# Attention with experts: v's two halves side by side in one 128-column operand, output halves added, scaling on GpSimd for two heads at once

## What was changed

The unsplit products end one head earlier, so that the split ones cover whole pairs of heads. For those, v's halves of a tile lie side by side (`v_both`, 128 columns), and each of pt_hi and pt_lo is streamed once against both: two matmuls instead of three, with one part of the output in partitions 0 to 63 and the other in 64 to 127. ScalarE copies the upper part to SBUF (`o_sums`), VectorE adds the lower part to it, and GpSimd multiplies two heads' sums with `inv_bc` into `x`. `inv_bc` and its semaphores are doubled.

```diff
-WHOLE = ALONE - 2
+WHOLE = HEADS
...
-        v_hi = sb("v_hi", VCOLS, F32R, place)
-        v_lo = sb("v_lo", VCOLS, F32R, place)
+        v_both = sb("v_both", 2 * VCOLS, F32R, place)
+        v_split_ways = v_both[:, :].rearrange("p (k w d) -> p k w d", k=UNITS, w=2)
+        v_hi, v_lo = v_split_ways[:, :, 0, :], v_split_ways[:, :, 1, :]
...
-        inv_bc = sb("inv_bc", SEQ, stack=place)
+        inv_bc = [sb(f"inv_bc{i}", SEQ, stack=place) for i in range(2)]
+        o_sums = [sb(f"o_sums{i}", SEQ, stack=place) for i in range(2)]
...
+        def pairs_scaled(n):
+            return (n - WHOLE) // 2
+        def x_here(eng, n):
+            for lot in range(2):
+                eng.wait_ge(o_read[lot], n)
+            need(eng, x_scaled, pairs_scaled(n))
...
 (sync)
-                need(sp, x_done[0], n - 1)
-                need(sp, x_done[1], n - 1)
+                if n >= 4:
+                    x_here(sp, (n // 2 - 1) * 2)
...
 (GpSimd)
+            def scale_outputs(m):
+                b, k = divmod(m, HEADS // 2)
+                for lot in range(2):
+                    pool.wait_ge(o_read[lot], 2 * m + 2)
+                for half in range(2):
+                    pool.wait_ge(inv_in[m % 2][half], (m // 2 + 1) * 16)
+                pool.tensor_tensor(x_kt[:, k, b * SEQ:(b + 1) * SEQ], o_sums[m % 2][:, :], inv_bc[m % 2][:, :],
+                                   ALU.mult).then_inc(x_scaled, 1)
...
                 if live(j + 2):
                     q_low(j + 2)
                     k_low(j + 2)
+                if live(j - 3) and j - 3 >= WHOLE and (j - 3) % 2:
+                    scale_outputs((j - 3) // 2)
...
 (ScalarE)
+            def keep_outputs(n):
+                m = n // 2
+                rows = slice(n % 2 * DH, (n % 2 + 1) * DH)
+                need(act, x_scaled, pairs_scaled((m - 1) * 2))
+                act.wait_ge(inv_turned, min(n + 2, NHEAD))
+                if live(n + 3):
+                    act.wait_ge(scores_ready[2], n + 4)
+                for lot, (_, q0, q1) in enumerate(LOTS):
+                    act.wait_ge(o_ready[lot], n + 1)
+                    cols = slice(O_COL[lot], O_COL[lot] + q1 - q0)
+                    act.activation(o_sums[m % 2][rows, q0:q1], o_bank[lot][DH:P, cols], ACT.Copy).then_inc(o_kept[lot], 1)
...
             for j in range(STEPS):
+                if live(j - 3) and j - 3 >= WHOLE:
+                    keep_outputs(j - 3)
                 if live(j - 2):
                     (transposed_whole if j - 2 < WHOLE else transposed_hi)(j - 2)
...
 (VectorE, outputs)
-                dve.wait_ge(inv_in[half], (n // 2 + 1) * 16)
+                if n < WHOLE:
+                    dve.wait_ge(inv_in[m % 2][half], (m // 2 + 1) * 16)
+                else:
+                    for lot in range(2):
+                        dve.wait_ge(o_kept[lot], n + 1 - WHOLE)
...
+                    else:
+                        dve.tensor_tensor(o_sums[m % 2][rows, q0:q1], o_bank[lot][0:DH, cols],
+                                          o_sums[m % 2][rows, q0:q1], ALU.add).then_inc(o_read[lot], 1)
...
 (TensorE, attend)
-                    whole = ((v_raw[n % VBUFS], pt_whole),)
-                    prods = [(vh, ph, kt, at) for kt, at in mine
-                             for vh, ph in (whole if n < WHOLE else
-                                            ((v_hi, pt_hi), (v_lo, pt_hi), (v_hi, pt_lo)))]
-                    for m, (vh, ph, kt, at) in enumerate(prods):
-                        last = pe.matmul(o_bank[lot][0:DH, at0:at0 + ROWS[u]], vh[:, kt * DH:(kt + 1) * DH],
-                                         ph[:, at:at + ROWS[u]], start=m == 0, stop=m == len(prods) - 1)
+                    if n < WHOLE:
+                        prods = [(v_raw[n % VBUFS][:, kt * DH:(kt + 1) * DH], DH, pt_whole, at) for kt, at in mine]
+                    else:
+                        prods = [(v_both[:, kt * P:(kt + 1) * P], P, ph, at) for kt, at in mine for ph in (pt_hi, pt_lo)]
+                    for m, (vt, rows, ph, at) in enumerate(prods):
+                        last = pe.matmul(o_bank[lot][0:rows, at0:at0 + ROWS[u]], vt, ph[:, at:at + ROWS[u]],
+                                         start=m == 0, stop=m == len(prods) - 1)
```

More of the change, by code:

```diff
@@ L222, in attention_experts @@
         bias_in = [sem(f"bias_in{i}") for i in range(2)]
-        inv_in = [sem(f"inv_in{i}") for i in range(2)]
+        inv_in = [[sem(f"inv_in{i}{half}") for half in range(2)] for i in range(2)]
         inv_out = [sem(f"inv_out{i}") for i in range(INV_SLOTS)]
@@ L245, in attention_experts @@
         o_ready = [sem(f"o_ready{j}") for j in range(2)]
-        x_done = [sem(f"x_done{j}") for j in range(2)]
+        o_read = [sem(f"o_read{j}") for j in range(2)]
+        x_scaled = sem("x_scaled")
+        o_kept = [sem(f"o_kept{j}") for j in range(2)]
         dp_in = sem("dp_in")
@@ L397, in keep_x @@
             def keep_x(b):
-                for lot in range(2):
-                    sp.wait_ge(x_done[lot], (b + 1) * HEADS)
+                x_here(sp, (b + 1) * HEADS)
                 cols = slice(b * SEQ, (b + 1) * SEQ)
@@ L451, in load_inv @@
                 sp.wait_ge(inv_out[slot], (n // INV_SLOTS + 1) * 16)
-                need(sp, x_done[0], n - 1)
-                need(sp, x_done[1], n - 1)
-                sp.dma_start(inv_bc[half * DH:(half + 1) * DH, :],
-                             inv_dram[slot:slot + 1, 0:SEQ].to_broadcast([DH, SEQ])).then_inc(inv_in[half], 16)
+                if n >= 4:
+                    x_here(sp, (n // 2 - 1) * 2)
+                sp.dma_start(inv_bc[n // 2 % 2][half * DH:(half + 1) * DH, :],
+                             inv_dram[slot:slot + 1, 0:SEQ].to_broadcast([DH, SEQ])).then_inc(inv_in[n // 2 % 2][half], 16)
             load_qk(0)
@@ L571, in v_split @@
                 need(pool, o_ready[1], n)
-                pool.tensor_tensor(v_hi[:, :], raw[:, :], zero[:, 0:1].to_broadcast([P, VCOLS]), ALU.add)\
+                raw = raw[:, :].rearrange("p (k d) -> p k d", k=UNITS)
+                pool.tensor_tensor(v_hi, raw, zero[:, 0:1].to_broadcast([P, UNITS, DH]), ALU.add)\
                     .then_inc(v_hi_done, 1)
                 pool.wait_ge(v_hi_done, n + 1 - WHOLE)
-                pool.tensor_tensor(v_lo[:, :], raw[:, :], v_hi[:, :].bitcast(F32),
+                pool.tensor_tensor(v_lo, raw, v_hi.bitcast(F32),
                                    ALU.subtract).then_inc(v_lo_done, 1)
+            def scale_outputs(m):
[6 more added lines that the diff above has]
+                                   ALU.mult).then_inc(x_scaled, 1)
             def weights_lo(c):
@@ L621, in group_hi @@
                 if r < GROUPS:
-                    for b in range(2):
-                        act.wait_ge(x_done[b], heads_of(g))
+                    x_here(act, heads_of(g))
                 act.activation(tiled(xg_hi), group_cols(g), ACT.Copy).then_inc(xg_hi_done, 1)
@@ L938, in outputs @@
                 b, h = divmod(n, HEADS)
-                half = n % 2
+                half, m = n % 2, n // 2
                 rows = slice(half * DH, (half + 1) * DH)
-                dve.wait_ge(inv_in[half], (n // 2 + 1) * 16)
+                if n < WHOLE:
[3 more added lines that the diff above has]
+                        dve.wait_ge(o_kept[lot], n + 1 - WHOLE)
                 dve.wait_ge(inv_turned, min(n + 2, NHEAD))
@@ L946, in outputs @@
                     dve.wait_ge(o_ready[lot], n + 1)
-                    dve.tensor_tensor(x_kt[rows, h // 2, b * SEQ + q0:b * SEQ + q1],
-                                      o_bank[lot][0:DH, O_COL[lot]:O_COL[lot] + q1 - q0], inv_bc[rows, q0:q1],
-                                      ALU.mult).then_inc(x_done[lot], 1)
+                    cols = slice(O_COL[lot], O_COL[lot] + q1 - q0)
+                    if n < WHOLE:
+                        dve.tensor_tensor(x_kt[rows, h // 2, b * SEQ + q0:b * SEQ + q1], o_bank[lot][0:DH, cols],
+                                          inv_bc[m % 2][rows, q0:q1], ALU.mult).then_inc(o_read[lot], 1)
+                    else:
+                        dve.tensor_tensor(o_sums[m % 2][rows, q0:q1], o_bank[lot][0:DH, cols],
+                                          o_sums[m % 2][rows, q0:q1], ALU.add).then_inc(o_read[lot], 1)
             def transposed_whole(n):
@@ L1085, in attend @@
                 pe.wait_ge(pt_lo_done[1], n + 1)
-                need(pe, x_done[lot], n)
+                need(pe, o_read[lot], n)
                 units, q0, _ = LOTS[lot]
@@ L1216, in _ @@
                 need(pe, inv_kept, min(j - 1, NHEAD))
-                need(pe, x_done[1], j - 2)
+                need(pe, o_read[1], j - 2)
                 if live(j - 2):
@@ L1241, in _ @@
                         for b in range(2):
-                            pe.wait_ge(x_done[b], NHEAD)
+                            pe.wait_ge(o_read[b], NHEAD)
                     for done in range(TILES) if r == BESIDE else (t,):
```

## The program it belongs to

```python
scores = scale * np.matmul(q, k.transpose(0, 1, 3, 2))
scores = np.where(mask, scores + bias[None], -1000000000.0)   # mask: 0 <= i - j < 128
attn = np.exp(scores - np.max(scores, axis=-1, keepdims=True))
attn = attn / (np.sum(attn, axis=-1, keepdims=True) + 1e-09)
o = np.matmul(attn, v)
x = o.transpose(0, 2, 1, 3).reshape(B * S, H * D)
for e in range(4):
    out += p[:, e:e + 1] * (np.maximum(x @ w1[e], 0.0) @ w2[e])
```

## Where the time went without the edit

| | |
|---|---|
| median of 3 runs | 949.41 us |
| the profiled execution | 947.95 us, span 946.2 us |
| mean granted TensorE clock | 0.996 of full speed |
| busy over the span: TensorE matmul, weight load | 95%, 86% |
| busy over the span: VectorE, ScalarE, GpSimd | 57%, 40% (382.5 us), 24% |
| 125 to 150 us: TensorE, VectorE, ScalarE, GpSimd busy | 25.00, 19.99, 13.17, 13.44 us of 25 |

### Its profile

How to read it: one execution, slowest core, us unless ns; L and a number is a source line. 1 busy time by engine, 2 the same in 40 slices (tenths; PEclk the granted TensorE clock), 3 DMA queues, 4 the chain that set the end, 5 groups by cost and what they waited for, 6 DMA issues and landing times.

```text
span 946.2 us, 14788 instructions
## 1 busy us (share of the span) xinstructions
PE 902.4 (95%) x5239; PEld 816.4 (86%) x5239; DVE 536.2 (57%) x1262; ACT 382.5 (40%) x1005; POOL 222.6 (24%) x236
## 2 busy tenths in 40 slices
PE   4877999999999999999999999999998999999998
PEld 3767988988989998988989889889898898898996
DVE  4877788887734326672644846726448467254331
ACT  4666755554603313541414525414145264141320
POOL 4666955554314220000000620000016200000000
PEclk9999999999999999999999999999999999999999
DMA  7678755555132121344033233440332334403102
GB/s 200 155 175 229 202 138 178 131 142 160 44 101 65 60 75 49 99 137 132 1 112 113 72 117 100 134 134 1 111 114 61 127 94 141 134 1 112 56 23 78
DMA packets 62136, 101.88 MB, mean 108 GB/s; under 512 B 9680, under 2 KB 33008, under 8 KB 61936
## 3 DMA queue, kind: packets, MB, share of 16 engines
q1 hardware_dynamic: 62064, 100.94, 36.1%
HBM read 76.19 MB, written 24.72 MB: 107 GB/s over the span
## 4 chain that ended last, share of the span: by engine, by line
PE 82%; DMA 7%; DVE 4%; SPq 2%; POOL 2%; issue 1%; ACT 0%; DVEq 0%; POOLq 0%; ACTq 0%
PE bank L1193 29%; PE bank L1175 22%; PE bank L1126 11%; PE bank L1135 10%; PE bank L1096 5%; PE bank L1110 3%; DMA inv_dram<-probs 3%; PE bank L1074 3%; DMA xs<-x_dram 2%; POOL wc_lo L595 1%; DMA stage<-w 1%; DMA qk_raw<-qk 1%; SPq L371 1%; DVE hs_lo L842 1%; SPq L395 1%
## 5 line engine op out<-in xcount | busy, mean ns | idle before, releaser
L1193 PE MATMUL bank<-w_hi,hs_hi 128*128 128x512 f32 x432 | 168.7, 391 | 7.5 <-DVE hs_lo L842 7.5
L1175 PE MATMUL bank<-xc_hi,wc_lo 128*128 128x384 f32 x504 | 168.5, 334 | 0.0
L1193 PE MATMUL bank<-w_hi,hs_lo 128*128 128x512 f32 x432 | 168.5, 390 | 0.0
L1175 PE MATMUL bank<-xc_lo,wc_hi 128*128 128x384 f32 x504 | 168.5, 334 | 0.0
L1175 PE MATMUL bank<-xc_hi,wc_hi 128*128 128x384 f32 x504 | 168.4, 334 | 0.0
L1193 PE MATMUL bank<-w_lo,hs_hi 128*128 128x512 f32 x432 | 168.4, 390 | 0.0
L662 ACT ACTIVATE snap<-bank 128x384 f32<-128x384 f32 x108 | 52.9, 490 | 193.6 <-PE bank L1175 193.5
L595 POOL TENSOR_TENSOR wc_lo<-stage,wc_hi 128x256 fp32r<-128x256 f32 x36 | 28.3, 814 | 406.6 <-DVE w_sums L799 406.6
L850 DVE SCALAR_TENSOR_TENSOR acc<-bank,share,acc 128x512 f32<-128x512 f32 x54 | 40.4, 747 | 136.3 <-PE bank L1193 136.3
L1193 PEld LDWEIGHTS bank<-w_hi,hs_hi 128*128 128x128 f32 x432 | 81.1, 188 | 26.3 <-DVE hs_lo L842 9.6
L836 DVE TENSOR_TENSOR snap<-bank,snap 128x384 f32<-128x384 f32 x108 | 60.2, 557 | 75.6 <-PE bank L1175 75.6
(11 more groups left out here) (98 smaller groups left out, 1696.4 us busy)
## 6 DMA issues: line engine op xcount, KB each, us to landing
qk_raw<-qk SPq DMA_DIRECT2D x64, 288.0 KB, 4.5
stage<-w SPq DMA_DIRECT2D x128, 128.0 KB, 2.6
acc_dram<-acc SPq DMA_DIRECT2D x54, 256.0 KB, 2.0
acc<-acc_dram SPq DMA_DIRECT2D x54, 256.0 KB, 2.9
xs<-x_dram SPq DMA_DIRECT2D x16, 768.0 KB, 5.1
inv_bc<-inv_dram SPq DMA_DIRECT2D x32, 144.0 KB, 3.0
x_dram<-x SPq DMA_DIRECT2D x4, 1152.0 KB, 6.4
out<-acc SPq DMA_DIRECT2D x18, 256.0 KB, 2.0
```

What stands on the lines that cost most here:

```text
L1175: last = pe.matmul(ps[:, 0:GROUP], wt[:, w], xt[:, at], start=first and k == 0 and m == 0, stop=k == HALF_K - 1 and m == 2, skip_group_che ...
L1193: last = pe.matmul(y_later[t % 2][:, :], ht[:, h], wt[:, f * DM:(f + 1) * DM], start=at == 0 and m == 0, stop=at == FT - 1 and m == 2)
```

## Measured

Slower: a run takes 2.1% more time than it did.

The changed kernel takes 970.12 us, the median of 4 runs (966.1 to 971.77), beside 950.29 us of the kernel before: a ratio of 1.0206, 95% interval 1.018 to 1.0231, so 19.8 us slower.

The account below looks back on a forecast made before the run. The prediction took TensorE to bound the attention stretch, with weight loads pacing the products with v. To 949.4 us it added 2 to 8 for loads and 1 to 3 for round ends, predicting 955 us, range 939 to 961.

Parts of the forecast that it names:

- The load term of the prediction: Products with v: 18 matmuls paced by 128-column loads at 0.10 to 0.115 us, adding 2 to 8 us over 23 heads.
- The hope on the other side: Products with v: 128-column loads pipeline like 64-column ones, 13 us come back less 2 to 3, 939 us; faster 0.24.
- The sum: Whole kernel: 949.4 us plus 2 to 8 for the loads plus 1 to 3 for the round ends.
- The price at the round ends: Where TensorE waits for pt_lo: ScalarE's added copies, 0.85 us per head, cost 1 us at each of three ends.
- the new order: During attention: GpSimd's scaling, 1.41 us for two heads, is off the chain; most of ScalarE's added copying hides behind TensorE.
- the likeliest case: Whole kernel: slower by over 0.5%, chance 0.52, against 0.24 for within 0.5% and 0.24 for faster.

## Review

### Why the kernel became slower, and where the prediction went wrong

**The main cause: the pace of the products with v is set by the operand that is loaded, and at the lower clock this costs more.** Two halves of v side by side make 18 matmuls of 27, but each loads 128 columns instead of 64. Loads, and with them matmuls, start 0.11 us apart instead of 0.06, also where only 64 columns are streamed. One head's products take 2.13 us instead of 1.73, and the step, which TensorE bounds, 8.58 us instead of 8.16. With the ninth head split and TensorE's part of the change, and nothing else, the kernel took 961.47 us; with the ninth head split alone 949.5, so the wide loads added 1.1%, 11 to 12 us. With 64-column loads and all the rest of the change it took 951.82 us, a ratio of 1.0048 against 1.0206, so without them some 15 us are gone. In every kernel with wide loads the distance to the kernel before grows by 2.34 to 2.40 us in each of two stretches of six heads, 0.40 us a head; in both kernels with narrow loads it grows by nothing (0.03 us at most). Over 23 heads that is, as an estimate, 9.2 us of the 19.8. At the lower clock the price is higher: one head's 18 wide products took 3.98 us there, and in the kernel with 64-column loads 27 narrow ones took 3.02.

The Trainium skill, "TensorE: Matmul & The Clock Gate", section "LDWEIGHTS (loading the stationary operand)", gives the load's time as its columns divided by 1.2, in ns; worked out from that, an estimate, 53 ns for 64 columns and 107 for 128. The distances between load starts in the traces agree, 0.06 and 0.11 us; the durations of their rows do not (0.14 and 0.19 us).

**The load term of the prediction: right in kind, too small.** It read the pace of wide loads from a single pair, 0.10 us, and went up to 0.115; the measured 0.11 us lies inside. It then set 2 to 8 us on the whole run from products of 1.8 to 2.1 us a head, and they take 2.13, just above: 0.40 us for each of 23 heads, 9.2 us. The hope on the other side, that 128-column loads go through as fast as 64-column ones and 13 us come back, is refuted by the load starts.

**The step that failed: it kept the clock of the kernel before.** The sum had no term for the clock, and no reason why not; the mean had been 0.996 in the kernel before. In the changed kernel's profiled execution it was 0.977. Between 80 and 100 us TensorE was granted 0.50 to 0.55, mostly the lower of its levels (1.2 GHz), and the kernel lost 8.4 us from head 7 to head 11. After the pause at the first round's end it was granted 0.50 and 0.54 in the next two stretches of 5 us: the transposes took 2.13 us instead of 1.02 and the products 3.98 instead of 2.13, and 6.1 us were lost over two heads. These two places, with the loads in them, are 14.5 of the 20.6 us that the attention lost in this execution. The four executions of the changed kernel go the same way: 971.77, 971.44 and 968.81 us at mean clocks of 0.977, 0.975 and 0.981, and 966.1 at 0.988. Why the clock fell in the start-up stays open: at 70 to 75 us, before the first wide product (81.47 us), it was 0.72.

**The price at the round ends was misplaced.** The prediction charged 1 us at each of three round ends, for ScalarE's added copies, which it put at 0.85 us a head; they took 0.59 and 0.21 us, so their size was right. The longer wait comes once and from elsewhere: at the end of the first round ScalarE rounds x of heads that GpSimd has only just scaled, and GpSimd's scaling stands behind its k subtraction. ScalarE waited 2.36 us for it instead of 0.26 for VectorE, and TensorE's pause grew from 1.83 to 2.9 us. The other two round ends cost nothing more: at the second TensorE paused 1.44 us instead of 1.83. With these two heads scaled first the wait was 0.75 us, the clock stayed full there in the execution looked at, and the ratio was 1.0148 instead of 1.0206.

**The ninth head was not priced.** It moves from unsplit to split products in the start-up. That alone took 949.5 us beside 945.48, 4 us (ratio 1.0047, 1.0022 to 1.0071).

**What held:** the new order is off the chain but for that one wait. Copies, additions and scaling with narrow loads gave a ratio of 1.0048, the ninth head alone 1.0047, though the one execution profiled with narrow loads had that wait and the low clock behind it as well. And the direction, slower, was the likeliest case.

The parts add up only roughly: 0.5% for the ninth head, 1.1% for the wide loads, nothing for the order by itself, 1.6% in all against 2.06%. Whether a rest is left where wide loads and the new order meet is not clear of noise: the interval of the kernel with the wide loads alone reaches 1.0192, that of the whole change begins at 1.018, and the two did not run beside each other. Taking the ninth and tenth heads back to unsplit products gave 1.015, the scaling put first 1.0148, and both 1.0103, which is about the loads' due (22 heads at 0.40 us are 8.8 us, 0.9%). How much of each step is the clock stays open: the low clock of the start-up was much shorter in one execution of the kernel with the scaling put first, whose start-up is that of the changed kernel, and single executions of it lay between 954.86 and 966.34 us.

### What to carry to other kernels

Count loaded columns, not matmuls, where few columns are streamed: two matmuls with 128 loaded columns cost more here (2 x 0.11 us) than three with 64 (3 x 0.06 us), and the distance between starts of loads in the timeline of the kernel before already showed it. Where a later engine's result newly stands between a group's last part and its consumer, look for the one step in which that group has just been finished; the average wait hides it. A forecast that lengthens pauses or thins out TensorE's work in a start-up needs a term for the clock, read from rows at the lower level.

### What the runs showed of the hardware that was not expected

The same pause did not always end the same way, not even within one execution. In the kernel before TensorE paused 1.83 us at the end of the first round and 1.83 us at the end of the second. At the first it kept its full clock; at the second, behind the row below, its clock fell, to a mean of 0.66 at 220 to 225 us:

```profile
220.14 1.57 PE L1110 MATMUL bank<-ident,probs 128*128 128x128 f32 x9 [1.83 <-DVE pt_lo L960]
```

With the ninth head alone split the pause at the first round's end was 1.83 us as well, and the clock fell there, as the windows of that kernel show:

```profile
150.00:155.00 5.00, 3.17 (x21) 0.95 0.96 354
155.00:160.00 5.00, 5.00 (x42) 0.70 0.61 166
```

That cost this execution 1.46 us. Over the first two round ends of all eight profiled executions the clock was kept behind one of five pauses of 1.83 us, behind both of 2.3 us and behind none of three of 2.9 to 3.02 us; behind six of 1.44 us it was always kept. So the length of the pause alone does not decide, one profile of a kernel with such pauses shows one of several outcomes, and a difference of some microseconds between two executions can be the clock alone. The Trainium skill, "TensorE: Matmul & The Clock Gate", section "What's actually happening", says that the monitor's window runs freely and does not reset with the kernel, so that the place of a clock change varies from run to run; unequal outcomes behind equal pauses would fit that, but no run here shows the window itself.
